# Expert attention values: one fp32 product per key block, or two fp32r products from high and low halves

**Profile.** How to read it: one execution, slowest core, us unless ns; L and a number is a source line. 1 busy time by engine, 2 the same in 40 slices (tenths; PEclk the granted TensorE clock), 3 DMA queues, 4 the chain that set the end, 5 groups by cost and what they waited for, 6 DMA issues and landing times.

```text
span 478.5 us, 7400 instructions
## 1 busy us (share of the span) xinstructions
PE 453.8 (95%) x2956; PEld 390.3 (82%) x2956; DVE 188.6 (39%) x417; ACT 169.2 (35%) x373; POOL 62.1 (13%) x63
## 2 busy tenths in 40 slices
PE   1999998999799998999989999999999999999996
PEld 1788987899688987898978888888888888888885
DVE  6687373764447655455143143231011111011110
ACT  1675235565487325577032132223011113011112
POOL 4386100000000411100053333000000000000000
PEclk9999997999889999999999999999999999999999
DMA  8983049200244525100023231002000002000002
GB/s 237 252 225 110 2 109 271 83 1 2 57 99 104 194 67 154 45 1 0 1 71 128 88 111 45 0 0 89 1 0 0 1 1 84 5 0 1 0 1 88
DMA packets 25346, 32.65 MB, mean 68 GB/s; under 512 B 14720, under 2 KB 14736, under 8 KB 25312
## 3 DMA queue, kind: packets, MB, share of 16 engines
q1 hardware_dynamic: 24656, 29.57, 21.3%
q0 software_dynamic: 656, 2.60, 1.9%
HBM read 25.87 MB, written 3.15 MB: 61 GB/s over the span
## 4 chain that ended last, share of the span: by engine, by line
PE 89%; DVE 4%; ACT 2%; DMA 2%; issue 1%; SPq 1%; ACTq 0%; DVEq 0%
PE ps L910 20%; PE ps L911 20%; PE ps L909 20%; PE ps L976 7%; PE ps L864 4%; PE ps L964 4%; PE ps L891 3%; PE ps L949 2%; PE ps L877 2%; PE ps L950 2%; PE ps L903 2%; DMA vT<-in_v_cols 1%; PE ps L984 1%; SPq L300 1%; PE ps L867 1%
## 5 line engine op out<-in xcount | busy, mean ns | idle before, releaser
L769 DVE SCALAR_TENSOR_TENSOR h_lo<-ps,h_hi 128x512 fp32r<-128x512 f32 x48 | 33.2, 691 | 140.6 <-ACT h_hi L532 139.9
L532 ACT ACTIVATE h_hi<-ps 128x512 fp32r<-128x512 f32 x48 | 28.7, 597 | 143.2 <-PE ps L911 143.0
L911 PE MATMUL ps<-h_hi,w2b_lo 128*128 128x512 f32 x156 | 61.4, 393 | 0.0
L910 PE MATMUL ps<-h_lo,w2b_hi 128*128 128x512 f32 x156 | 61.3, 393 | 0.0
L909 PE MATMUL ps<-h_hi,w2b_hi 128*128 128x512 f32 x156 | 60.7, 389 | 0.0
L976 PE MATMUL ps<-v_exp,probsT 128*128 128x65 f32 x336 | 44.8, 276 | 0.0
L976 PEld LDWEIGHTS ps<-v_exp,probsT 128*128 128x128 f32 x336 | 42.9, 199 | 0.4
L864 PE MATMUL ps<-k_win,q_bd 128*128 128x120 f32 x192 | 29.5, 303 | 13.4 <-DVE k_win L620 10.7
L721 DVE TENSOR_REDUCE neg_max<-ps 128x1 f32<-128x768 f32 (+5 forms) x48 | 29.5, 620 | 26.9 <-PE ps L952 26.4
L864 PEld LDWEIGHTS ps<-k_win,q_bd 128*128 128x128 f32 x192 | 27.0, 215 | 14.8 <-issue 14.3
L910 PE MATMUL ps<-y_lo,wf_hi 128*128 128x512 f32 x96 | 38.1, 397 | 0.0
(11 more groups left out here) (134 smaller groups left out, 860.1 us busy)
## 6 DMA issues: line engine op xcount, KB each, us to landing
v_win<-in_v_rows SPq DMA_DIRECT2D x24, 195.0 KB, 3.0
stage<-in_w_up SPq DMA_DIRECT2D x8, 512.0 KB, 3.9
w_stage<-in_w_down SPq DMA_DIRECT2D x16, 256.0 KB, 4.3
kT<-in_k_cols SPq DMA_DIRECT2D x8, 400.0 KB, 6.1
q_bd<-in_q_tiles SPq DMA_DIRECT2D x48, 64.0 KB, 4.0
vT<-in_v_cols SPq DMA_DIRECT2D x8, 384.0 KB, 5.7
q_b<-q_a SPq DMA_DIRECT2D x16, 192.0 KB, 3.2
out_t<-out_sb SPq DMA_DIRECT2D x12, 256.0 KB, 2.0
```

Source lines behind the costliest of these rows:

```text
L532: nc.scalar.activation(h_hi[:, n % 2, :], bank(4 + n % 2), ACT.Relu).then_inc(h_hi_made, 1)
L769: nc.vector.scalar_tensor_tensor(h_lo[:, n % 2, :], bank(4 + n % 2), 0.0, h_hi[:, n % 2, :], ALU.max, ALU.subtract).then_inc(h_ready, 1)
L910: mm(out, w_hi, x_lo, start=False, stop=False, skip_group_check=True)
L911: return mm(out, w_lo, x_hi, start=False, stop=stop, skip_group_check=True)
```

**Timings so far.**

| what | value |
|---|---|
| measured time, median of 3 runs | 480.4 us (478.4 to 482.55) |
| profiled execution: its time, its span | 480.27 us, 478.5 us |
| busy share of the span: TensorE, VectorE, ScalarE, GpSimd | 95%, 39%, 35%, 13% |
| 210 to 225 us (expert attention, second batch): TensorE, VectorE, ScalarE, GpSimd busy | 14.78, 9.17, 10.89, 0.00 us of 15.00, granted clock 1.00 |
| 76 to 122 us: records and busy time of the value products | 168 records, 23.2 us |
| GpSimd copy of 128x772 to fp32r | 0.83 us each |

**Reference program.**

```python
for e in range(E):                      # E = 4, B = 2, S = 768, Hd = 64
    q, k, v = x @ wq[e], x @ wk[e], x @ wv[e]
    scores = scale * (q @ k.transpose(0, 2, 1))
    scores = np.where(causal, -1000000000.0, scores)
    scores = scores - scores.max(-1, keepdims=True)
    a = np.exp(scores)
    a /= a.sum(-1, keepdims=True) + 1e-09
    ye = a @ v @ wo[e]
    ...
```

**Modification.** The values of an expert are kept as a high half in fp32r (ScalarE rounds the projection) and a low half (VectorE subtracts), side by side in 128 columns. The transposed probabilities are split in the same way. For a wide unit, but not for the last pair, ScalarE evacuates them as fp32 and GpSimd makes both halves ("pooled"); for the others ScalarE writes the high half and VectorE the low half straight from the bank ("direct"). A key block's values are then two fp32r products: the high probabilities by both halves of the values (128 columns), and the low probabilities by the high half (64 columns). The row sums come from the exponential's own accumulation, not from a column of ones. VectorE multiplies a quad's 512 columns by the weights and adds the two halves. The values follow the transposes by three steps rather than one, and two tiles of other work move into the end of the loop. GpSimd splits a part of the feed-forward weights later.

```diff
+VALUES_LAG = 5
+def pooled(u):
+    return u % 2 == 0 and u < UNITS - 2
...
-        v_exp = expert.place("v_exp", [P, NI, E, DV], F32)
+        v_hl = expert.place("v_hl", [P, NI, E, 2 * D], F32R)
...
+        def split_T(half, u, a, z):
+            return (small_hi, small_lo)[half][:, u // 2 % 2, a:z] if u % 2 else big_T(half, u // 2 % 2, a, z)
...
+            def split_big(b, u):
...
+                nc.gpsimd.tensor_copy(split_T(0, u, 0, w), probsT[:, u // 2 % 2, 0:w]).then_inc(pooled_hi, 1)
+                pool.wait_ge(pooled_hi, n + 1)
+                nc.gpsimd.tensor_tensor(split_T(1, u, 0, w), probsT[:, u // 2 % 2, 0:w], split_T(0, u, 0, w),
+                                        ALU.subtract).then_inc(pooled_ready, 1)
...
                 nc.scalar.activation(probs[:, u % 2, 0:w], scores_of(u, 0, w), ACT.Exp,
-                                     bias=neg_max[:, u % 2:u % 2 + 1]).then_inc(p_ready, 1)
+                                     bias=neg_max[:, u % 2:u % 2 + 1],
+                                     accum_out=rows[:, u // 4, 1 - u % 2, e:e + 1]).then_inc(p_ready, 1)
...
-                        nc.scalar.activation(probsT[:, u % 2, P * a:P * z], bank(4 + k % 2, 0, P * (z - a)), copy
-                                             ).then_inc(t_freed, 1)
+                        if pooled(u):
...
+                            nc.scalar.activation(probsT[:, u // 2 % 2, P * a:P * z], here, copy).then_inc(t_copied, 1)
+                        else:
...
+                            nc.scalar.activation(split_T(0, u, P * a, P * z), here, copy).then_inc(direct_hi, 1)
...
+            def direct_low(b, u):
...
+                nc.vector.tensor_tensor(split_T(1, u, 0, w), bank(4 + k % 2, 0, w), split_T(0, u, 0, w), ALU.subtract
+                                        ).then_inc(direct_ready, 1)
...
-                nc.vector.tensor_tensor(y_all[:, both, pair, :], o[:, :, :, 0:D],
-                                        weight[:].unsqueeze(3).to_broadcast([P, 2, 2, D]), ALU.mult
+                nc.vector.tensor_tensor(y_parts, o, weight[:].unsqueeze(3).to_broadcast([P, 2, 2, 2 * D]), ALU.mult
+                                        ).then_inc(parts_made, 1)
+                dve.wait_ge(parts_made, b * QUADS + q + 1)
+                nc.vector.tensor_tensor(y_all[:, both, pair, :], y_parts[:, :, :, 0:D], y_parts[:, :, :, D:2 * D], ALU.add
                                         ).then_inc(y_ready, 1)
...
                 for j in range(n):
-                    last = mm(bank(quad_bank(u // 4), o, o + DV), probsT[:, u % 2, P * j:P * j + P],
-                              v_exp[:, j, e, :], start=(j == 0), stop=(j == n - 1))
+                    mm(bank(quad_bank(u // 4), o, o + P), split_T(0, u, P * j, P * j + P), v_hl[:, j, e, :],
+                       start=(j == 0), stop=False, skip_group_check=True)
+                    last = mm(bank(quad_bank(u // 4), o, o + D), split_T(1, u, P * j, P * j + P), v_hl[:, j, e, 0:D],
+                              start=False, stop=(j == n - 1), skip_group_check=True)
...
-                for step in range(2, UNITS + 3):
+                for step in range(2, UNITS + VALUES_LAG):
...
-                    if 0 <= step - 3 < UNITS:
-                        unit_values(b, step - 3)
+                    if 0 <= step - VALUES_LAG < UNITS:
+                        unit_values(b, step - VALUES_LAG)
+                    if step in (UNITS + 2, UNITS + 3):
+                        if b + 1 < B:
+                            local_scores(b + 1, step - UNITS - 2)
+                        else:
+                            residual(0, step - UNITS - 2)
```

More of the change, by code:

```diff
@@ L62, in key_blocks, with nth_pooled, nth_direct @@
     return i + 1
+VALUES_LAG = 5
+def pooled(u):
+    return u % 2 == 0 and u < UNITS - 2
+NPOOLED = sum(pooled(u) for u in range(UNITS))
+NDIRECT = UNITS - NPOOLED
+def nth_pooled(u):
+    return sum(pooled(n) for n in range(u))
+def nth_direct(u):
+    return u - nth_pooled(u)
 def cuts(width):
@@ L127, in build @@
         neg_max = sb("neg_max", [P, 2], F32)
+        rows = sb("rows", [P, QUADS, 2, 2], F32)
         eden = sb("eden", [P, 2, 2], F32)
@@ L154, in build @@
         win_lo = proj.place("win_lo", [P, KC, CIN], F32R)
+        x_at = proj.at
         xT_hi = proj.place("xT_hi", [P, KC, S], F32R)
@@ L159, in build @@
         vT = proj.place("vT", [P, PAIRS, S], F32)
+        proj.at = x_at
+        small_hi = proj.place("small_hi", [P, 2, S // 2], F32R)
+        small_lo = proj.place("small_lo", [P, 2, S // 2], F32R)
         proj.again()
@@ L163, in build @@
         W2A = 3
+        proj.at = v_at
         w2a_hi = proj.place("w2a_hi", [P, W2A, DM], F32R)
         w2a_lo = proj.place("w2a_lo", [P, W2A, DM], F32R)
-        expert = Region("expert", 60.125)
+        expert = Region("expert", 66)
         q_a = expert.place("q_a", [P, E, S], F32R)
@@ L173, in build @@
         y_all = expert.place("y_all", [P, NI, E, D], F32)
-        v_exp = expert.place("v_exp", [P, NI, E, DV], F32)
+        v_hl = expert.place("v_hl", [P, NI, E, 2 * D], F32R)
         x_tok = sb("x_tok", [P, 2, PAIRS, D], F32)
+        y_parts = x_tok[:].rearrange("p i c d -> p (i c d)").rearrange("p (i c k) -> p i c k", i=2, c=2)
         expert.again()
@@ L210, in scores_of, with big_T @@
             return bank(2 * (u % 2), start + a, start + z)
+        def big_T(half, k, a, z):
+            return (y_hi, y_lo)[half][:, k, S + a:S + z]
+        def split_T(half, u, a, z):
+            return (small_hi, small_lo)[half][:, u // 2 % 2, a:z] if u % 2 else big_T(half, u // 2 % 2, a, z)
         def quad_bank(q):
@@ L238, in w2, with copied_after @@
             return (w2a_hi[:, m, :], w2a_lo[:, m, :]) if m < W2A else (w2b_hi[:, m - W2A, :], w2b_lo[:, m - W2A, :])
+        ncopied = sum(pooled(n) for n, _, _ in uses)
+        def copied_after(b, k):
+            return b * ncopied + sum(pooled(n) for n, _, _ in uses[:k + 1])
         def names(text):
@@ L256, in build @@
             "pool_step queries_zeroed band_made ident_made sums_zeroed causal_made mixing_made before_made")
-        vwin_ones, vexp_ones, weights_split, wo_split, prep_split = names(
-            "vwin_ones vexp_ones weights_split wo_split prep_split")
+        vwin_ones, weights_split, wo_split, prep_split = names(
+            "vwin_ones weights_split wo_split prep_split")
         local_done, key_max_made, summary_keys, sums_made, sums_done, summary_values, kwin_ready = names(
@@ L265, in build @@
             "local_pv_done den_made rden_made x_ready xT_done x_hi_made x_lo_made")
-        vproj_done, vexp_made, logits_made, qk_done, q_hi_made, k_hi_made, q_lo_made, k_lo_made = names(
-            "vproj_done vexp_made logits_made qk_done q_hi_made k_hi_made q_lo_made k_lo_made")
+        vproj_done, v_hi_made, v_lo_made, logits_made, qk_done, q_hi_made, k_hi_made, q_lo_made, k_lo_made = names(
+            "vproj_done v_hi_made v_lo_made logits_made qk_done q_hi_made k_hi_made q_lo_made k_lo_made")
         gate_step, gate_shifted, gate_exps, gate_ready = names("gate_step gate_shifted gate_exps gate_ready")
-        s_done, neg_max_made, p_ready, t_done, t_freed, pv_done, eden_made, erden_made, weight_made, y_ready = names(
-            "s_done neg_max_made p_ready t_done t_freed pv_done eden_made erden_made weight_made y_ready")
+        s_done, neg_max_made, p_ready, t_done, pv_done, eden_made, erden_made, weight_made, y_ready = names(
+            "s_done neg_max_made p_ready t_done pv_done eden_made erden_made weight_made y_ready")
+        t_copied, pooled_hi, pooled_ready, direct_hi, direct_ready, parts_made = names(
+            "t_copied pooled_hi pooled_ready direct_hi direct_ready parts_made")
         g_done, g_hi_made, g_lo_made, mixed, y_hi_made, y_lo_made = names(
@@ L426, in _ @@
             pool.sem_inc(mixing_made, 1)
+            def split_big(b, u):
+                w = P * key_blocks(tile_expert(u)[0])
+                n = b * NPOOLED + nth_pooled(u)
+                pool.wait_ge(t_copied, copied_after(b, use_end[u] - 1))
+                if u >= 4:
+                    pool.wait_ge(pv_done, b * UNITS + u - 3)
+                nc.gpsimd.tensor_copy(split_T(0, u, 0, w), probsT[:, u // 2 % 2, 0:w]).then_inc(pooled_hi, 1)
+                pool.wait_ge(pooled_hi, n + 1)
+                nc.gpsimd.tensor_tensor(split_T(1, u, 0, w), probsT[:, u // 2 % 2, 0:w], split_T(0, u, 0, w),
+                                        ALU.subtract).then_inc(pooled_ready, 1)
+            for u in range(0, UNITS - 2, 2):
+                split_big(0, u)
             pool.wait_ge(scores_done, B * NT)
@@ L430, in _ @@
             for i in range(NPREP):
+                if i == 2:
+                    for u in range(0, UNITS - 2, 2):
+                        split_big(1, u)
                 raw = stage[:, i % 2, :].rearrange("p (k j) -> p k j", k=KC)
@@ L498, in unit_evacuate, with v_high @@
```

(71 more changed lines are left out.)

7 lines of the change are left out of this document (2 added, 5 removed).

**Effect.** The kernel now needs 4.3% more time.

The kernel after takes 502.39 us (median of 4 runs, 500.16 to 508.28), against 481.48 us for the kernel before on the same chip: a ratio of 1.0431, 95% interval 1.0366 to 1.0496. The profiled execution has a span of 499.1 us, 20.6 us more than before.

The account below looks back on a forecast made before the run. TensorE was taken to bound the expert attention: products +4.5 us and handover -2.6 us, with the rest off the path, sum to about +2 us. Forecast 482 us, range 475 to 491 us.

Parts of the forecast that it names:

- The rest stays off the path: Expert attention: GpSimd's halves fit a pair of units, lag hides latency, VectorE's some 4 us per batch fits its room.
- a pair of units 3.6 us: Expert loops: time within which GpSimd's subtraction (1.84 us) and copy (0.83 us) of 772 columns were to fit.
- What the products cost: TensorE, expert attention: wide product 0.12 us, narrow 0.11, so 0.23 us a block, 0.027 more, times 168 blocks: +4.5 us.
- a faster handover from values to scores: TensorE: slow handover, 0.09 us after wide units, about 0.02 after narrow, may vanish; 48 units at 0.055 us: -2.6 us.
- The slower way that it named: TensorE: both products cost 0.14 us, 0.077 us more per block, giving 493 us; slower by over 1% had chance 0.30.

**Why the prediction was wrong.**

The prediction was 482 us, within 475 to 491; the time is 502.39 us, 4.3% slower.

- **The main cause.** VectorE's queue became too long ahead of the row maxima. Per quad, the normalisation of the experts' output now multiplies 512 columns and adds 256 (0.69 and 0.42 us in place of 0.42). An addition of 128x4 in it, whose input moved from PSUM to SBUF, stands still while GpSimd subtracts, for up to 1.32 us in place of 0.16. The row maximum comes late (in one quad it starts at 92.18 us, with the scores complete soon after 89.13), so does the exponential, and TensorE waits for it: 12.3 us in all, 3.8 us before. Each against the kernel before on the same chip: with a lighter normalisation alone (one product of 256 columns, no addition) it took 487.08 us, 1.4% more; with GpSimd's subtraction cut to 64 columns alone 494.49 us, 2.8% more; with both 484.43 us, 1.0% more. The two account for 16 of the 21 us.
- **The clock multiplies the wait.** Behind waits of 1.68, 1.12 and 1.47 us within the loops, TensorE ran at the lower of its two levels: the stretches of the trace there show a granted clock of 0.50 to 0.54. A stretch of 6.4 us at 0.50 also follows the waits of 2.01 and 0.76 us at the start of the second loop. In the two expert loops it was at that level for about 30 us, 6 before. If TensorE loses half of such time, that is an estimated 12 us of the 20.6 us of span. With the lighter normalisation alone TensorE still waited 9.2 us for exponentials, but was at the lower level for about 3 us: an estimated 13 of the 14 us that this run gained came back through the clock.
- **The step that failed.** "The rest stays off the path": the prediction set what VectorE does additionally (4 us per batch) against its free time over the loop. The size was too small: in the first loop VectorE was busy for 41.96 us, 30.72 before, and 5.8 of the 11.2 us more are the low halves of the probabilities. Above all, the row maximum needs VectorE at a given moment, and its operations run one after another in the order of its program. What counts is what stands ahead of the maximum in one step: in the quad just named, 3.56 us between a low half and the next row maximum (0.94 us of it work that is not of the change), where the prediction itself gave a pair of units 3.6 us. GpSimd was also judged by whether its own results arrive in time. They did; TensorE shows no wait for them. That it stops VectorE meanwhile was not considered.
- **What the products cost came out near, in part by luck.** The prediction added 0.027 us for each of 168 blocks (4.5 us) and took 2.6 us back for a faster handover from values to scores, about 2 us in all. Measured: 0.22 us a block for 0.203, about 3 us in all, and the handover to a score product of 384 columns unchanged at 0.26 us. The prediction took 0.09 us of it for a mark of wide units, but it seems to go with the width of the score product: behind a narrow unit's values the kernel before has it too (88.89 to 89.15 us). The kernel before with just the two fp32r products in it took 482.83 us, by the ratio 2.5 us more than without. The wide product passed in 0.14 us, not 0.12, the narrow one in 0.08, not 0.11, and the saving at the handover was not there: the errors nearly cancelled.
- **The slower way that it named was not the one.** It was a dearer product (0.14 us each, 493 us). The wide one does take 0.14 us, but the narrow one 0.08.
- **Not shown to cost.** ScalarE's read of the accumulated row sums, 0.2 us after each of 48 exponentials, is new and lies between exponential and scores. Without it, and with the light normalisation, the kernel took 489.9 us, no better than the 487.08 with it; but the clock was lower in that run (0.91 in both loops for 1.00 and 0.97), so this says little of the read itself. With it, with the low halves and with the values three steps behind the transposes, the kernel with the lighter normalisation and the short subtraction took 484.43 us, so that together they cost little beside the products.
- **What stays open.** The wider normalisation put into the kernel before, with the products, took 483.71 us, 0.6% more than the kernel before, against 0.5% with the products alone: it costs only in company, and which part of it (the low halves, the place in the queue, GpSimd's work) is needed isn't settled. Queueing the normalisation behind the wide unit's row maximum made the kernel slower still (512.99 us), and faster only with GpSimd's subtraction cut short (486.86 us). The trace shows the hold in both orders, worth by the ratios some 24 us in one and 7.5 in the other. TensorE's waits on ScalarE and VectorE in the loops are about equal in the two orders with the full subtraction (12.4 us with the later place, 13.1 with the earlier), so the 11 us between them lie mostly in the time at the lower clock (56 us against 30; half of the difference is an estimated 13 us). Why the clock fell behind one wait and not behind another is open: with the subtraction cut short it was 1.00 behind a wait of 2.08 us within the first loop. No run kept the waits and changed only the clock.

**What to carry to other kernels.**

Before putting work on an engine with free time, look at what it hands to the bottleneck and count, in order of its queue, what stands ahead of that at the narrowest moment; a mean busy share hides it. When GpSimd is given long operations on SBUF, look through VectorE's queue for operations with two SBUF inputs, or small SBUF-to-SBUF ones with a constant, and reckon with each of them lasting until GpSimd's is over. Taking one away need not help: without the held addition the kernel took 500.63 us, and the next operation with two SBUF inputs was held in its place. A wait of over a microsecond on TensorE can cost more than itself, so read the granted clock behind it.

**What the runs showed of the hardware.**

- VectorE's addition of a constant on 128x4 elements (SBUF to SBUF) took 0.16 us alone and up to 1.32 us beside GpSimd's subtraction; a product of 128x4 with both inputs in SBUF up to 1.43 us for 0.16, an addition of 256 columns up to 1.76 us for 0.42, a subtraction of 512 columns up to 2.17 us for 0.69. Reciprocals of 128x4 (158 to 181 ns in all runs) and operations with an input from PSUM (the product of 512 columns 690 to 693 ns) were not held. The section "Who interferes with whom" of the Trainium skill's page "SBUF — State Buffer" draws this line: at most one SBUF input and no two-port form means no contention. These rows agree with it.
- An fp32r product of 128 columns passed in 0.14 us and one of 64 columns behind it in 0.08 us, at full clock.
- An exponential that accumulates its row sums appears as two instructions on ScalarE, the second a read of the accumulator of about 0.2 us.
- TensorE's granted clock was 0.50 from 93.7 to 97.0 us in the kernel after, behind a wait of 1.68 us; with GpSimd's subtraction cut short it was 1.00 from 104.9 to 110.0 us, behind a wait of 2.08 us.
